# A causal mask moved from bf16 matmuls on TensorE to a predicated copy on VectorE, with ScalarE's copies of transposes ahead of the square

## The edit

In halves 1 to 7 the two mask matmuls of a step go. VectorE instead waits for the scores of both experts, writes -1e30 into the two diagonal blocks with one predicated copy, waits for that copy, and then takes the maxima. So that one access pattern reaches both blocks, the score banks of steps up to 512 keys are numbered in another way. ScalarE's step now goes exponentials, relu, copies of the transposes, square; before it went exponentials, relu, square, copies. A constant tile is filled by GpSimd at the start. Half 0 keeps its matmuls.

```diff
--- before.py
+++ after.py
@@ -127,6 +127,7 @@
         ident = sb("ident", [P, P])
         ident_b = sb("ident_b", [P, P], BF16)
         later_b = sb("later_b", [P, P], BF16)
+        masked_out = sb("masked_out", [P, P])
         before = sb("before", [P, P])
         tri = sb("tri", [P, E, E])
         begin = sb("begin", [R, 2 * PAIRS * SEG])
@@ -196,6 +197,7 @@
         proj_psum, proj_act, proj_dve = sem("proj_psum"), sem("proj_by_act"), sem("proj_by_dve")
         gate_step, gate_max, gate_exp, gate_ready = sem("gate_step"), sem("gate_max"), sem("gate_exp"), sem("gate_ready")
         score_psum, max_ready, prob_ready = sem("score_psum"), sem("max_ready"), sem("prob_ready")
+        score_masked = sem("score_masked")
         prob_scaled = sem("prob_scaled")
         pt_psum, pt_ready = sem("pt_psum"), sem("pt_ready")
         rinv_step, oT_psum, oT_ready = sem("rinv_step"), sem("oT_psum"), sem("oT_ready")
@@ -214,9 +216,16 @@
                 w = width(h, i)
                 return bank[:, 2 + e, 0:w]
             if qt_of(h, i) < 4:
-                lo = 2 * e + i % 2
+                lo = 2 * (i % 2) + e
                 return bank[:, lo, :]
             return bank[:, 2 * e:2 * e + 2, :].rearrange("p a x -> p (a x)")
+
+        def diagonal_blocks(h, i):
+
+            lo = qt_of(h, i) * P
+            if lo < 512:
+                return bank[:, 2 * (i % 2):2 * (i % 2) + 2, lo:lo + P]
+            return bank[:, 1:4:2, lo - 512:lo - 512 + P]
 
         def width(h, i):
             return (qt_of(h, i) + 1) * P
@@ -319,6 +328,7 @@
             g.memset(ident[:, :], 0.0)
             g.memset(ident_b[:, :], 0.0)
             g.memset(later_b[:, :], 0.0)
+            g.memset(masked_out[:, :], NEG)
             g.memset(before[:, :], 1.0)
             g.memset(tri[:, :, :], 1.0).then_inc(memset_done, 1)
             pool.wait_ge(memset_done, 1)
@@ -424,22 +434,20 @@
         def _(act):
             a = nc.scalar
 
-            def mix(hh, q):
-
-
-                if q >= MIX_HID or q % KT != KT - 1:
-                    return
-                m = q // KT
+            def relu(hh, m):
+
                 n = hh * FT + m
                 act.wait_ge(hid_psum, n + 1)
                 if n >= 2:
                     act.wait_ge(k2_ready, n - 1)
                 a.activation(act_sb[:, m % 2, :], bank[:, mix_bank(hh, m), 0:TOK], ACT.Relu).then_inc(relu_ready, 1)
-                for i in ([m - 1] if m > 0 else []) + ([m] if m == FT - 1 else []):
-                    act.wait_ge(relu_ready, hh * FT + i + 1)
-                    if i == 0 and hh > 0:
-                        act.wait_ge(f_psum, hh * HC)
-                    a.activation(k2_sb[:, i, :], act_sb[:, i % 2, :], ACT.Square).then_inc(k2_ready, 1)
+
+            def square(hh, m):
+
+                act.wait_ge(relu_ready, hh * FT + m + 1)
+                if m == 0 and hh > 0:
+                    act.wait_ge(f_psum, hh * HC)
+                a.activation(k2_sb[:, m, :], act_sb[:, m % 2, :], ACT.Square).then_inc(k2_ready, 1)
 
             def exponentials(h, i):
                 w = width(h, i)
@@ -464,12 +472,19 @@
                 act.wait_ge(oT_psum, m + 1)
                 a.copy(oT_sb[:, m % QM, (m // QM) * P:(m // QM + 1) * P], bank[:, 4, 0:P]).then_inc(oT_ready, 1)
 
-            def attention_step(h, i, fill):
+            def attention_step(h, i):
                 if i < STEPS:
                     exponentials(h, i)
-                for q in fill_a(i)[0] + fill_a(i)[1] if fill else ():
-                    mix(h - 1, q)
-                if 1 <= i <= STEPS:
+                    relu(h - 1, i)
+                    if i >= 1:
+                        transposed(h, i - 1)
+                        square(h - 1, i - 1)
+                else:
+                    relu(h - 1, i)
+                    square(h - 1, i - 1)
+                    relu(h - 1, i + 1)
+                    square(h - 1, i)
+                    square(h - 1, i + 1)
                     transposed(h, i - 1)
 
             def diagonal(n):
@@ -595,7 +610,7 @@
             for h in range(NHF):
                 if h > 0:
                     for i in range(A_STEPS - 1):
-                        attention_step(h, i, True)
+                        attention_step(h, i)
                 if h == LAST:
                     break
                 if h > 0:
@@ -621,8 +636,11 @@
                 for t in range(KT):
                     scaled(LAST, i, t)
             sigmoids(LAST)
-            for q in range(MIX_HID):
-                mix(LAST, q)
+            relu(LAST, 0)
+            for m in range(1, FT):
+                relu(LAST, m)
+                square(LAST, m - 1)
+            square(LAST, FT - 1)
 
         @block.vector
         def _(dve):
@@ -674,9 +692,15 @@
 
             def maxima(h, i):
                 w = width(h, i)
+                if h > 0:
+                    dve.wait_ge(score_psum, h * TILES + 2 * i + 2)
+                    d.copy_predicated(diagonal_blocks(h, i), bc(before[:, :].bitcast(mybir.dt.int32).unsqueeze(1), [P, 2, P]),
+                                      bc(masked_out[:, :].unsqueeze(1), [P, 2, P])).then_inc(score_masked, 1)
+                    dve.wait_ge(score_masked, (h - 1) * STEPS + i + 1)
                 for e in range(2):
                     n = 2 * i + e
-                    dve.wait_ge(score_psum, h * TILES + n + 1)
+                    if h == 0:
+                        dve.wait_ge(score_psum, n + 1)
                     d.tensor_reduce(nmax[:, n:n + 1], scores(h, i, e)[:, 0:w], axis=AX.X, op=ALU.max, negate=True).then_inc(max_ready, 1)
 
             def scale(h, m):
@@ -982,8 +1006,11 @@
                     hi = min(w, lo + 512)
                     for e in range(2):
                         rows = slice(HD * e, HD * e + HD)
-                        mm(scores(h, i, e)[:, lo:hi], qk_sb[rows, m, q0:w], qk_sb[rows, QM + m, lo:hi], stop=hi != w)
-                for e in range(2):
+                        x = mm(scores(h, i, e)[:, lo:hi], qk_sb[rows, m, q0:w], qk_sb[rows, QM + m, lo:hi],
+                               stop=h > 0 or hi != w)
+                        if h > 0 and hi == w:
+                            x.then_inc(score_psum, 1)
+                for e in range(2 if h == 0 else 0):
                     mm(scores(h, i, e)[:, q0:w], ident_b[:, :], later_b[:, :], start=False).then_inc(score_psum, 1)
 
             def output(h, m):
```

## What the kernel has to compute

```python
# batch 4, 8 heads, 768 tokens, head 48; D = 384
x = linear_attention(r, k, v, w, u)            # [4, 768, 384]
logits = x @ w_gate                            # 4 experts, the top 2 are used
for e in range(E):
    q, k, v = x @ wq[e], x @ wk[e], x @ wv[e]  # 64 columns each
    scores = scale * (q @ k.transpose(0, 2, 1))
    causal = np.triu(np.ones((S, S), dtype=bool), 1)
    scores = np.where(causal, -1000000000.0, scores)
    a = softmax(scores)
    out += gate[e] * (a @ v @ wo[e])
xk, xr = lerp(mu_k, out, shifted(out)), lerp(mu_r, out, shifted(out))
k = np.maximum(xk @ w_k, 0.0)                  # 1024 columns
y = sigmoid(xr @ w_r) * (k * k @ w_v)
```

## The kernel as it stood

| what | before |
|---|---|
| median time of 3 runs | 703.1 us (702.91 to 703.39) |
| time of the profiled execution | 703.36 us |
| its span | 701.6 us |
| TensorE matmul busy | 683.9 us (97%) |
| TensorE weight load busy | 448.6 us (64%) |
| VectorE busy | 385.7 us (55%) |
| ScalarE busy | 320.9 us (46%) |
| GpSimd busy | 153.7 us (22%) |
| share of TensorE in the chain that ended last | 93% |
| mean granted TensorE clock | 0.995 |

### One profiled run, no edit

One profiled execution on the slowest core, in us unless ns is written; L12 is line 12 of the kernel. 1 busy time (PEld: TensorE's weight loads), 2 busy tenths in 40 slices (PEclk: granted clock), 3 DMA queues, 4 the chain that ended last, 5 costly groups with the idle time before them and its releaser, 6 DMA issues.

```text
span 701.6 us, 12410 instructions
## 1 busy us (share of the span) xinstructions
PE 683.9 (97%) x4864; PEld 448.6 (64%) x4864; DVE 385.7 (55%) x753; ACT 320.9 (46%) x805; POOL 153.7 (22%) x199
## 2 busy tenths in 40 slices
PE   7969999999999999999999999999999999999998
PEld 7856666666656665666656665666665666566554
DVE  7897986382854656537463738637476223551200
ACT  2454566522662266622655227662175314563340
POOL 7772530053201601017010522004320000000000
PEclk9998999999999999999999999999999999999999
DMA  9996500004400080000800044000000000000000
GB/s 230 298 348 182 171 14 1 1 1 127 140 1 1 24 242 2 1 1 24 242 2 1 1 119 147 2 1 1 35 1 2 1 23 12 1 1 12 23 0 35
DMA packets 36922, 43.37 MB, mean 62 GB/s; under 512 B 2560, under 2 KB 27264, under 8 KB 36608
## 3 DMA queue, kind: packets, MB, share of 16 engines
q1 hardware_dynamic: 36864, 42.57, 20.8%
HBM read 37.84 MB, written 4.72 MB: 61 GB/s over the span
## 4 chain that ended last, share of the span: by engine, by line
PE 93%; DVE 3%; ACT 1%; POOL 1%; issue 1%; DVEq 0%; POOLq 0%; ACTq 0%
PE bank L924 81%; PE bank L928 6%; PE bank L1087 3%; PE bank L1083 3%; DVE idec L652 1%; DVE att L713 0%; ACT k_sb L442 0%; ACT shared L460 0%; DVE nmax L680 0%; DVE shared L693 0%; POOL rk_sb L345 0%; ACT shared L451 0%; DVE dec L644 0%; DVE cmp L761 0%; POOL rk_sb L343 0%
## 5 line engine op out<-in xcount | busy, mean ns | idle before, releaser
L924 PE MATMUL bank<-wv_sb,k_sb 128*128 128x384 f32 x384 | 139.4, 497 | 0.0
L924 PE MATMUL bank<-xk_sb,wk_sb 128*128 128x384 f32 x384 | 138.1, 499 | 0.0
L924 PEld LDWEIGHTS bank<-xk_sb,wk_sb 128*128 128x128 f32 x384 | 68.4, 190 | 42.9 <-issue 5.5
L924 PEld LDWEIGHTS bank<-wv_sb,k_sb 128*128 128x128 f32 x384 | 67.5, 190 | 38.8 <-issue 3.7
L652 DVE RECIPROCAL idec<-dec 112x260 f32<-112x260 f32 x48 | 82.8, 1755 | 0.5
L451 ACT ACTIVATE shared<-bank,nmax 128x128 f32<-128x128 f32 (+5 forms) x96 | 59.9, 629 | 47.3 <-DVE nmax L680 47.3
L680 DVE TENSOR_REDUCE nmax<-bank 128x1 f32<-128x128 f32 (+5 forms) x96 | 55.4, 619 | 46.7 <-PE bank L924 46.7
L376 POOL TENSOR_TENSOR state<-state,carry 112x512 f32<-112x512 f32 x20 | 22.0, 1099 | 260.1 <-DVE state L732 133.4
L924 PE MATMUL bank<-xT_sb,wqk_sb 128*128 128x384 f32 (+1 forms) x240 | 64.1, 424 | 0.6 <-ACT xT_sb L498 0.6
L481 ACT ACTIVATE att<-ident,bonus 128x128 f32<-128x128 f32 x192 | 58.0, 391 | 13.7 <-DVE bonus L660 10.7
L673 DVE TENSOR_TENSOR out_sb<-bank,sg_sb 128x384 f32<-128x384 f32 x24 | 13.4, 557 | 85.2 <-PE bank L924 84.9
(11 more groups left out here) (91 smaller groups left out, 922.2 us busy)
## 6 DMA issues: line engine op xcount, KB each, us to landing
rk_sb<-in_rk SPq DMA_DIRECT2D x24, 384.0 KB, 7.1
v_sb<-in_v SPq DMA_DIRECT2D x24, 256.0 KB, 7.5
w_sb<-in_wT SPq DMA_DIRECT2D x24, 227.5 KB, 4.8
r_sb<-in_rT SPq DMA_DIRECT2D x24, 224.0 KB, 5.1
k_sb<-in_kT SPq DMA_DIRECT2D x24, 224.0 KB, 6.3
out<-out_sb SPq DMA_DIRECT2D x24, 192.0 KB, 1.9
wk_sb<-in_w_k SPq DMA_DIRECT2D x1, 1536.0 KB, 12.3
wv_sb<-in_w_v SPq DMA_DIRECT2D x1, 1536.0 KB, 16.1
```

What stands on the lines that cost most here:

```text
L924: return nc.tensor.matmul(out, lhsT, rhs, start=start, stop=stop)
```

## Timing with the edit

Change in run time: -0.68%.

| what | before | after |
|---|---|---|
| median time, 6 runs each | 703.25 us | 698.58 us |
| ratio, with 95% interval | 1 | 0.9932 (0.992 to 0.9944) |
| span of the profiled execution | 701.6 us | 696.6 us |
| TensorE matmul busy | 683.9 us | 676.7 us |
| VectorE busy | 385.7 us | 403.1 us |

The change makes the kernel 4.7 us faster. Of the ten runs of one kernel further down (the mask alone), one took 1751.36 us and is left out of its ratio. 0.4 us of the 5.0 us between the spans lies behind the last matmuls. Up to the start of the last block of matmuls the difference is 682.63 - 678.05 = 4.58 us.

The account below looks back on a forecast made before the run. The prediction took TensorE to bound the kernel and summed 703.1 - 8.8 (mask matmuls) - 0.8 (waits) + 0.8 (exposed weight loads) + 0.2 (memset) = 694.5 us, with a range of 691.5 to 699.0 us.

Parts of the forecast that it names:

- TensorE bounds the kernel, and what leaves its queue is gained: TensorE, busy for 97% of the span and 93% of the chain of waits, sets the end; its removed work counts.
- That part's size: Two bf16 mask matmuls gone from TensorE in 42 steps: 8.8 us, plus 0.8 us of waits, less 0.8 us.
- The predicated copy takes 0.4 to 0.45 us, and the exponentials come 0.4 to 0.5 us later: On VectorE ahead of the maxima: 256 columns take 0.4 to 0.45 us, exponentials come some 0.4 to 0.5 us later.
- This is off the path: The later exponentials cost nothing if TensorE has slack: in a 768-key step 1.55 us shrinks to about 0.9 us.
- The forecast's strongest way to a slower kernel: In 16 steps over 512 keys the next scores wait some 0.8 us each, ending near 706 us; slower had chance 0.04.
- ScalarE's order removes 0.8 us of waits: With ScalarE's copy of the transposes ahead of the square, 0.8 us of 1.8 us of such waits vanish.
- 0.2 us once for the extra memset at the start: The added memset stands ahead of GpSimd's first signal and may cost 0.2 us once.

Follow-up runs that it names:

- the mask alone: The changed kernel with ScalarE's order of before, square ahead of the copies of the transposes, the mask staying on VectorE: 704.87 us, ratio 1.0023 to the kernel before.

## Afterwards

### Why the prediction was right or wrong

The forecast was 694.5 us, in a range of 691.5 to 699.0 us, faster with a chance of 0.93. The kernel took 698.58 us: the direction and the range hold, but the likeliest case promised 8.75 us against 703.25 us and 4.7 us came. The time lies 0.4 us inside the slow end of the range, and no term of the forecast's sum led to that end: that it was wide enough is luck as far as the mechanism goes. Point by point:

- *TensorE bounds the kernel, and what leaves its queue is gained.* Right in the main. The kernel got faster because two bf16 mask matmuls left TensorE's queue in each of 42 steps. With no mask at all in these steps, neither by matmul nor by copy, the time was 695.5 us, and the steps were 8.3 us shorter in sum.
- *That part's size: 42 times 0.21 us, plus 0.8 us of vanished waits, less 0.8 us for exposed weight loads, so 8.8 us.* The sum was 0.5 us too high, and errors in its terms offset each other. Without the copy the gain was 0.22 us in a step of 640 or 768 keys, 0.25 us in one of 384 keys, and 0.41 us in one of 256 keys, with the waits for the transposes in it. Steps 0 and 1 of the halves, 14 of the 42, gave 0.7 us in sum where 2.9 us were counted: 0.08 us in step 0, about 0.07 us in step 1 of a long half, and 0.05 us lost in step 1 of a short one, where TensorE now waits for the relu. What the weight loads cost by themselves no run shows.
- *The predicated copy takes 0.4 to 0.45 us, and the exponentials come 0.4 to 0.5 us later.* Right for one step: 0.432 us in the mean, and 0.47 us from its start to the maxima.
- *This is off the path.* **This step failed.** The slack is the time from the end of a step's exponentials to the next scores, which overwrite their banks. The forecast read it from one 768-key step, where it shrank from 1.55 to 0.98 us as forecast (0.9 us), and carried it over to all steps. In step 1 of a long half (the odd halves, which begin with 512 keys) the slack was 0.31 us in half 3 and 0.12 us in half 1, and the delay was 0.89 us and 1.08 us, since the copies of step 0 and step 1 stand in one chain with the scaling between them. TensorE then waited 1.00 us once and 0.61 us three times for the exponentials, which is the 2.8 us by which these waits grew. With the mask matmuls put back in those two steps of the long halves alone the kernel took 696.24 us. The forecast's strongest way to a slower kernel named this mechanism, next scores that wait behind the copy, but placed it in the 16 steps over 512 keys, where it did not occur, and asked for a copy of well over 1 us.
- *ScalarE's order removes 0.8 us of waits.* The sign was right, the size was half of what came, and the role was not seen. With the order alone the kernel took 701.65 us, 1.65 us less than before; with the mask moved and the old order it took 704.87 us, 1.6 us more than before. With the mask moved and the old order, no pair of mask matmuls runs on TensorE while ScalarE still has the square ahead of the copies, and the output matmuls waited for the copies 17 times, 6.4 us in sum, against 7 times and 1.8 us before. With the mask on VectorE, the order is worth 704.87 - 698.58 = 6.3 us.
- *0.2 us once for the extra memset at the start.* Right in place and near in size: the first matmul, which waits for GpSimd, began at 4.01 us and not at 3.87 us, 0.14 us later, and at 3.99 to 4.00 us in the other three kernels with the memset. By half 1 it no longer shows: that half began 0.18 us earlier than before, and among the experiments up to 0.6 us later.

The main cause of the measured 4.7 us, then: 8.3 us of mask matmuls and waits left TensorE, and 3.9 us came back behind the copy on VectorE, about 3.2 us of them in step 1 of the long halves and 0.5 us in step 2 of the short ones (each the difference between the changed kernel and the one without a mask). That makes 4.4 us over the 42 steps; the rest lies ahead of half 1 and behind the last matmuls.

The Trainium skill, in "TensorE: Matmul & The Clock Gate", section "Back-to-back issue gap", puts a 128-column matmul at about 56 ns from issue to issue when isolated and at about 81 ns in a stream of weight loads and matmuls. As an estimate from that page the pair would cost 0.11 to 0.16 us. The trace agrees on the isolated figure in one thing, the two mask matmuls starting 0.06 us apart (0.28 us for the pair, 0.219 us for one at the least), but between float32 matmuls the pair took 0.21 to 0.25 us out of most steps and 0.08 us out of step 0; the measurement decides.

### What to carry to other kernels

Work taken from the engine that bounds a kernel and put on a less busy one is only free where its latency fits into the slack, and slack has to be read at each kind of step, above all the first ones of a stage, where several delayed operations stand in one chain. One comfortable step proves nothing for the tight one: here 8 steps of 42 made most of the loss, and putting the mask matmuls back in these alone gave 2.3 us more. When matmuls go from a stream, look also at what they covered, and pull the operation that the next matmul waits for ahead of the ones in the same queue that nobody waits for.

### What was unexpected

- The two parts of the change, the mask on VectorE and ScalarE's order, which give +1.6 us and -1.65 us alone, gave -4.7 us together.
- A pair of bf16 128 x 128 matmuls costs very different amounts by its neighbours: 0.08 us in step 0, ahead of 384-column matmuls, and 0.22 to 0.25 us ahead of the output matmuls. Why, no run shows.
- A predicated copy of 2 x 128 float32 columns in PSUM took 0.432 us, and one of 512 columns 0.727 us.
